# A two-layer fp32 kernel: step 0's product from unsplit operands, the second tile's scans moved to step 0, and a new order in step 10

**Profiler page.** The page is one execution under the profiler, slowest core; times in us unless marked ns, Lnnn a source line. Parts: engine busy times, 40 slices in busy tenths (PEclk is TensorE's granted clock), DMA queues, the critical chain, the costliest instruction groups (busy, mean ns, idle before and its releaser), DMA issues.

```text
span 1085.6 us, 12204 instructions
## 1 busy us (share of the span) xinstructions
PE 1055.1 (97%) x4626; PEld 875.3 (81%) x4626; DVE 957.4 (88%) x809; ACT 880.3 (81%) x887; POOL 251.8 (23%) x124
## 2 busy tenths in 40 slices
PE   7687999999999999999999999999999999999998
PEld 6566888888888888888888888888888888888887
DVE  6999899999998999999999999999999999887822
ACT  6878889788888788878888978888888888887664
POOL 2553222222221212121212121212121212121100
PEclk8999999999999999999999999999999999999999
DMA  8674310000000001001001000000000100000000
GB/s 245 119 160 73 58 40 18 1 22 34 4 20 20 20 10 30 20 10 30 20 1 39 20 0 20 21 20 20 20 20 11 30 20 1 1 20 1 1 20 19
DMA packets 21675, 34.14 MB, mean 31 GB/s; under 512 B 1393, under 2 KB 9841, under 8 KB 21617
## 3 DMA queue, kind: packets, MB, share of 16 engines
q0 software_dynamic: 10112, 12.58, 6.1%
q1 hardware_dynamic: 10944, 19.80, 5.7%
q10 hardware_dynamic: 560, 0.98, 0.3%
HBM read 27.14 MB, written 6.23 MB: 31 GB/s over the span
## 4 chain that ended last, share of the span: by engine, by line
PE 90%; DVE 4%; ACT 3%; issue 2%; DMA 1%; POOL 0%; ACTq 0%; DVEq 0%; POOLq 0%
PE h L267 44%; PE y L267 43%; PE y L329 3%; DVE g_hi L640 1%; DVE lin_sb L628 1%; DMA win_raw<-moe_w_in_dram 1%; DVE relu_sb L645 1%; ACT q_sb L493 0%; DVE q_sb L649 0%; ACT lin_sb L487 0%; DVE p_sb L633 0%; ACT q_sb L498 0%; PE h L300 0%; DVE p_sb L653 0%; DVE g_lo L655 0%
## 5 line engine op out<-in xcount | busy, mean ns | idle before, releaser
L770 POOL TENSOR_TENSOR g_lo<-relu_sb,g_hi 128x1024 fp32r<-128x1024 f32 (+1 forms) x86 | 205.8, 2393 | 722.1 <-ACT q_sb L493 689.8
L267 PE MATMUL h<-x_hi,win_hi 128*128 128x512 f32 (+1 forms) x764 | 297.7, 390 | 6.4 <-DVE p_sb L633 3.3
L267 PE MATMUL y<-g_hi,wout_hi 128*128 128x512 f32 (+1 forms) x724 | 282.4, 390 | 17.1 <-POOL g_lo L763 15.7
L267 PE MATMUL h<-x_lo,win_hi 128*128 128x512 f32 (+1 forms) x764 | 297.2, 389 | 0.0
L267 PE MATMUL h<-x_hi,win_lo 128*128 128x512 f32 (+1 forms) x764 | 297.1, 389 | 0.0
L267 PE MATMUL y<-g_lo,wout_hi 128*128 128x512 f32 (+1 forms) x724 | 281.5, 389 | 0.0
L267 PE MATMUL y<-g_hi,wout_lo 128*128 128x512 f32 (+1 forms) x724 | 281.4, 389 | 0.0
L470 ACT ACTIVATE relu_sb<-h 128x1024 f32<-128x1024 f32 (+1 forms) x96 | 97.9, 1020 | 160.4 <-PE h L267 144.5
L628 DVE TENSOR_TENSOR lin_sb<-lin_sb,h 128x1024 f32<-128x1024 f32 (+1 forms) x96 | 116.1, 1209 | 68.4 <-ACT q_sb L493 67.4
L267 PEld LDWEIGHTS y<-g_hi,wout_hi 128*128 128x128 f32 x724 | 136.8, 189 | 47.9 <-issue 18.4
L267 PEld LDWEIGHTS h<-x_hi,win_hi 128*128 128x128 f32 x764 | 144.1, 189 | 37.6 <-issue 7.6
(11 more groups left out here) (77 smaller groups left out, 1028.4 us busy)
## 6 DMA issues: line engine op xcount, KB each, us to landing
hid_sb<-x_dram SPq DMA_DIRECT2D x11, 512.0 KB, 3.7
gate_sb<-f_logit_dram SPq DMA_DIRECT2D x20, 256.0 KB, 2.6
out_dram<-y_sb SPq DMA_DIRECT2D x10, 512.0 KB, 2.8
wout_hi<-moe_w_out_dram POOLq DMA_DIRECT2D x7, 512.0 KB, 4.3
wout_lo<-moe_w_out_dram POOLq DMA_DIRECT2D x7, 512.0 KB, 7.0
win_hi<-moe_w_in_dram POOLq DMA_DIRECT2D x5, 512.0 KB, 4.4
win_lo<-moe_w_in_dram POOLq DMA_DIRECT2D x5, 512.0 KB, 7.5
win_raw<-moe_w_in_dram SPq DMA_DIRECT2D x2, 512.0 KB, 8.5
```

The costliest lines, as they stand in the source:

```text
L267: last = nc.tensor.matmul(dst, w[wi], m[mi], start=start and i == 0, stop=stop and i == 2)
L770: nc.gpsimd.tensor_tensor(lo, act2, hi.bitcast(F32), ALU.subtract).then_inc(g2lo_done, 1)
```

**Old kernel.**

| | kernel before |
|---|---|
| median of 3 runs | 1086.69 us |
| the profiled execution, own time / span | 1087.39 us / 1085.6 us |
| TensorE matmuls (PE), busy | 1055.1 us (97%) |
| VectorE (DVE), busy | 957.4 us (88%) |
| ScalarE (ACT), busy | 880.3 us (81%) |
| GpSimd (POOL), busy | 251.8 us (23%) |
| longest total wait of PE | 15.7 us, 6 times, for `g_lo` of L763 |

**Task.**

```python
f = lower_bound + (1 - lower_bound) * sigmoid(f_logit)
h_t = f_t * h_(t-1) + (1 - f_t) * x_t           # scan along 6080 tokens
h = scan @ w_in1                                # 256 -> 2048
P = a0 + a1*h + a2*h**2 + a3*h**3
Q = 1 + |b0|*|h| + |b1|*h**2
y = (P / (Q + 1e-6)) @ w_out1                   # 2048 -> 256
r = max(y @ w_in2, 0)                           # 256 -> 2048
out = (r * r) @ w_out2                          # 2048 -> 256
```

**Patch.**

- **Step 0's up1.** Its 12 matmuls on split operands become 4 matmuls in plain fp32, on the scan's output and the raw weights as loaded. Piece 0 is loaded in two halves, by two queues; half 1 (used in step 1) is split first, half 0 (used again only in step 8) is split later, on ScalarE in step 2 and GpSimd in step 3. The three `ahead` matmuls between are gone, and there are 13 ahead of the first product, for 15.
- **Tile 1's scans.** Its x is loaded into a buffer of its own, `x_second`, and its two scans run on VectorE one before step 0 and one in step 0. The gates of tile 1 are finished on ScalarE before step 0. `x1_rest(1)`, the low part of tile 1's x, moves two operations later within step 6.
- **Weight pieces.** Pieces 1 and 2 get their high part by a casting transfer and their low part on GpSimd; piece 3 is split wholly by transfers. VectorE's `round_piece` and `lo_piece` are gone.
- **Orders.** In step 1 ScalarE does `positive(0)` before `linear(1)`. In step 10 ScalarE does `x2_round(0)` before `linear(10)`, TensorE runs 10 matmuls on constant operands before up2's first, and VectorE, not GpSimd, makes the low part of the first squares, `g2_rest(0)`.

```diff
--- before.py
+++ after.py
@@ -20,7 +20,7 @@
-AHEAD, BETWEEN = 15, 3
+AHEAD, AHEAD_UP2 = 13, 10
@@ -62,7 +62,7 @@
-        with nc.sbuf_tensor("gate_first", [P, KD, TOK], F32) as gate_first:
+        with nc.sbuf_tensor("gate_first", [P, KD, TOK], F32) as gate_first, nc.sbuf_tensor("x_second", [P, KD, TOK], F32) as x_second:
...
@@ -145,11 +146,14 @@
-            return 3 if t == 1 else 5
+            return -1 if t == 1 else 5
             return (gate_first if t == 0 else y_sb if t == 2 else gate_sb)[:, k, 0:width(t)]
+        def hid_of(t):
+            return (x_second if t == 1 else hid_sb)[:, :, 0:width(t)]
@@ -163,10 +167,12 @@
         def g2_wait(eng, m):
-            if m >= LAST:
-                eng.wait_ge(g2lo_last, m + 1 - LAST)
+            if m == 0:
+                eng.wait_ge(g2lo_dve, 1)
+            elif m >= LAST:
+                eng.wait_ge(g2lo_dve, m + 2 - LAST)
             else:
-                need(eng, g2lo_done, m + 1)
+                need(eng, g2lo_pool, m)
@@ -176,23 +182,18 @@
-        HI_DVE, LO_DVE, LO_POOL = (1, 2, 3), (1,), (2, 3)
-        SPLIT = 1 + len(HI_DVE)
-        CAST_STEP, NEGATE_STEP, ADD_STEP = -SPLIT - 2, 1 - SPLIT, 2 - SPLIT
+        LO_POOL = (1, 2)
+        SPLIT = 1 + len(LO_POOL)
+        CAST_STEP, NEGATE_STEP, ADD_STEP = -1 - SPLIT, 1 - SPLIT, 1 - SPLIT
             return z[:, :, i * GC * P:(i + 1) * GC * P]
-        def hi_wait(eng, c):
-            eng.wait_ge(w_hi_dve, HI_DVE.index(c) + 1)
             if c == 0:
-                eng.wait_ge(w_lo_dve, 2)
-            elif c in LO_DVE:
-                eng.wait_ge(w_lo_dve, LO_DVE.index(c) + 3)
+                eng.wait_ge(w_lo_dve, 1)
@@ -214,6 +215,10 @@
+        def load_half(eng, i):
+            src, (_, _, raw) = piece_of(0)
+            eng.dma_start(first_half(raw, i), first_half(src, i)).then_inc(w_first_loaded[i], 16)
@@ -228,21 +233,29 @@
             def load_x(t):
-                if t > 1:
+                if t == 2:
+                    sp.wait_ge(up1_done, 1)
+                    for k in range(KD):
+                        sp.wait_ge(x1lo_first[k], 1)
+                    sp.wait_ge(carried, 2)
+                    sp.wait_ge(x_loaded, 16)
+                if t > 2:
                     sp.wait_ge(x1lo_ready, t - 1)
-                sp.wait_ge(carried, t + 1)
-                sp.dma_start(hid_sb[:, :, 0:width(t)], cols_of(t, x_cols)).then_inc(x_loaded, 16)
+                    sp.wait_ge(carried, t + 1)
+                sp.dma_start(hid_of(t), cols_of(t, x_cols)).then_inc(x_loaded, 16)
             x0_in(sp, 0)
-            for t in (1, 2):
-                for k in range(KD):
-                    gate_in(sp, t, k)
-                load_piece(sp, t)
-            for c in range(3, SPLIT):
+            load_half(sp, 1)
+            for k in range(KD):
+                gate_in(sp, 1, k)
+            load_x(1)
+            for k in range(KD):
+                gate_in(sp, 2, k)
+            for c in LO_POOL:
                 load_piece(sp, c)
-            load_x(1)
@@ -288,31 +301,20 @@
-            def ahead(count):
+            def ahead(count, some):
                 for _ in range(count):
-                    nc.tensor.matmul(y2[:, 0, :], g1[0][:, 0, 0, 0:P], g1[0][:, 0, 0, :], start=True, stop=True)
+                    nc.tensor.matmul(y2[:, 0, :], some[:, 0:P], some, start=True, stop=True)
-                def half(wi, xi, k):
+                pe.wait_ge(w_first_loaded[0], 16)
+                for k in range(KD):
+                    pe.wait_ge(scanned, k + 1)
                     for c in range(GC):
-                        last = nc.tensor.matmul(h1[:, c, 0:HEAD], win[0][wi][:, k, c * P:(c + 1) * P], x1[xi][:, k, 0:HEAD],
-                                                start=wi == xi == k == 0, stop=wi == 1 and k == KD - 1)
-                    return last
-                pe.wait_ge(w_hi_act, 1)
-                pe.wait_ge(x1hi_first[0], 1)
-                half(0, 0, 0)
-                ahead(BETWEEN)
-                pe.wait_ge(x1hi_first[1], 1)
-                half(0, 0, 1)
-                for k in range(KD):
-                    pe.wait_ge(x1lo_first[k], 1)
-                    half(0, 1, k)
-                pe.wait_ge(w_lo_dve, 1)
-                half(1, 0, 0)
-                half(1, 0, 1).then_inc(up1_done, 1)
+                        last = nc.tensor.matmul(h1[:, c, 0:HEAD], win[0][2][:, k, c * P:(c + 1) * P], hid_sb[:, k, 0:HEAD],
+                                                start=k == 0, stop=k == KD - 1)
+                last.then_inc(up1_done, 1)
@@ -336,6 +338,12 @@
                 weight_wait(0, n)
+                if n == 1:
+                    for k in range(KD):
+                        pe.wait_ge(x1lo_first[k], 1)
+                if n == STEPS:
+                    pe.wait_ge(w_lo_pool, len(LO_POOL) + 1)
@@ -355,10 +363,11 @@
                 weight_wait(2, m)
+                if m == 0:
+                    ahead(AHEAD_UP2, win[0][0][:, 0, TOK:2 * TOK])
+                    pe.wait_ge(num_done, STEPS + 2)
                     pe.wait_ge(x2lo_ready, t + 1)
-                if m == 0:
-                    pe.wait_ge(num_done, STEPS + 2)
...
@@ -407,7 +416,7 @@
             x0_in(act, 1)
-            load_piece(act, 0)
+            load_half(act, 0)
...
@@ -513,18 +522,21 @@
+            def x1_first(k):
+                act.wait_ge(scanned, k + 1)
+                act.activation(x1[0][:, k, 0:HEAD], hid_sb[:, k, 0:HEAD], ACT.Copy).then_inc(x1hi_first[k], 1)
                 tanh_gate(0, k)
-            act.wait_ge(coef_ready, 1)
-            for k in range(KD):
+                act.wait_ge(coef_ready, 1)
                 affine_gate(0, k)
-            for i in range(2):
-                round_half(i)
-            for k in range(KD):
-                act.wait_ge(scanned, k + 1)
-                act.activation(x1[0][:, k, 0:HEAD], hid_sb[:, k, 0:HEAD], ACT.Copy).then_inc(x1hi_first[k], 1)
+            round_half(1)
+            x1_first(0)
                 tanh_gate(1, k)
+            x1_first(1)
+            for k in range(KD):
+                affine_gate(1, k)
@@ -540,8 +552,10 @@
                     absolute(n)
+                    positive(n - 1)
                     linear(n)
-                    reciprocal(n - 1)
+                    logarithm(n - 1)
+                    power(n - 1)
@@ -551,8 +565,8 @@
                     positive(n - 1)
+                    x2_round(0)
                     linear(n)
-                    x2_round(0)
@@ -574,8 +588,8 @@
                     negate_piece(n - NEGATE_STEP)
-                if n in (2, 3):
-                    affine_gate(1, n - 2)
+                if n == 2:
+                    round_half(0)
@@ -597,7 +611,7 @@
             def scan(t, k):
-                hid, f = hid_sb[:, k, 0:width(t)], gate_of(t, k)
+                hid, f = hid_of(t)[:, k, :], gate_of(t, k)
...
@@ -643,6 +657,9 @@
                     nc.vector.scalar_tensor_tensor(out=rest, in0=q, scalar=Q_ONE, in1=hi.bitcast(F32), op0=ALU.add, op1=ALU.mult).then_inc(back_done, 1)
+                    if n == STEPS - 3:
+                        x1_rest(1)
@@ -656,24 +673,14 @@
                 act2, hi, lo = square_of(m), g2[0][:, m % 2, :, 0:wide(m)], g2[1][:, m % 2, :, 0:wide(m)]
-                dve.wait_ge(down2_done, m - 1)
+                need(dve, down2_done, m - 1)
                 dve.wait_ge(square_done, m + 1)
-                nc.vector.tensor_tensor(lo, act2, hi.bitcast(F32), ALU.subtract).then_inc(g2lo_last, 1)
-            def round_piece(c):
-                hi, _, raw = piece_of(c)[1]
-                dve.wait_ge(w_loaded[c], 16)
-                nc.vector.tensor_copy(hi, raw).then_inc(w_hi_dve, 1)
+                nc.vector.tensor_tensor(lo, act2, hi.bitcast(F32), ALU.subtract).then_inc(g2lo_dve, 1)
                 hi, lo, raw = (first_half(z, i) for z in piece_of(0)[1])
-                dve.wait_ge(w_hi_act, i + 1)
-                nc.vector.tensor_tensor(lo, raw, hi.bitcast(F32), ALU.subtract).then_inc(w_lo_dve, 1)
-            def lo_piece(c):
-                hi, lo, raw = piece_of(c)[1]
-                hi_wait(dve, c)
+                dve.wait_ge(w_hi_act, 1)
@@ -690,22 +697,14 @@
                 nc.vector.tensor_tensor(x1[1][:, k, 0:HEAD], hid_sb[:, k, 0:HEAD], x1[0][:, k, 0:HEAD].bitcast(F32), ALU.subtract).then_inc(x1lo_first[k], 1)
-            for i in range(2):
-                lo_half(i)
             keep_state(0)
-            round_piece(1)
-            lo_piece(1)
-            round_piece(2)
+            lo_half(1)
+            scan(1, 0)
                     numerator(n)
-                if n == 0:
-                    round_piece(3)
-                if n == STEPS - 2:
-                    x1_rest(1)
...
@@ -728,9 +727,16 @@
         def _(pool):
+            def lo_half(i):
+                hi, lo, raw = (first_half(z, i) for z in piece_of(0)[1])
+                pool.wait_ge(w_hi_act, 2)
```

(48 more changed lines are left out.)

**Effect.** New time over old: 0.9942, so faster.

| | before | after |
|---|---|---|
| median, runs | 1087.06 us, 4 | 1080.31 us, 4 (1079.8 to 1080.67) |
| ratio, 95% interval | | 0.9942 (0.9929 to 0.9954) |
| profiled execution, own time / span | 1087.39 / 1085.6 us | 1080.37 / 1078.6 us |
| mean granted TensorE clock | 0.992 | 0.996 |

The kernel became 6.75 us faster by the medians; the two profiled spans differ by 7.0 us. First the start, in the timeline of all engines of the changed kernel; these lines answer to the earlier trace rows.

What follows compares the result with a forecast made beforehand. VectorE sets the pace before 100 us, TensorE is busy unbroken from about 102 us, so VectorE's gains move the end almost one for one: 2.2 + 3.7 + 1.3 - 0.9 = 6.3 us, so 1080.4 us, range 1077.5 to 1083.8.

Steps and rivals of the forecast that it cites:

- The start: Step 0: ScalarE's `linear` begins near 13 us instead of 15.26 us, as plain operands finish TensorE's product sooner; gain 2.2 us.
- GpSimd's part coming late: A weight part from GpSimd comes late and pushes back TensorE's unbroken stretch; about 1089 us, slower given 0.04.
- The scans: Tile 1's two VectorE scans leave steps 3 and 4 for waits before step 0 and between steps 0 and 1; gain 3.7 us.
- The waits: VectorE's 0.60 us before tile 1's `x_lo` and 0.88 us before layer two's `x_lo` should go; gain 1.3 us.
- less 0.9 us: Cost set against the gains: `g2_rest(0)` on VectorE and GpSimd's later weight parts, together about 0.9 us.
- The way to end slower: Late GpSimd weight part, or ten extra matmuls at half clock before up2's first, delays TensorE; about 1089 us, slower given 0.04.

**Why the total was right, and which steps were not.**

**Main cause.** The gain is work and hold-ups taken out of VectorE's chain in the first 110 us, and the largest part is tile 1's two scans, moved out of steps 3 and 4. With them back there the kernel took 1082.9 us, 2.7 us more by the ratios (0.9967 for 0.9942). Second is the order around step 10: with its three changes undone the kernel took 1082.1 us, 1.8 us more by the medians and 1.7 us by the spans. With step 0's product from split operands again it took 1080.8 us, 0.5 us more, which the runs do not resolve. If these add, they make about 5 of the 6.75 us; the rest was not run alone. By the starts of VectorE's steps the 7.09 us are 0.70 us by step 2, 3.44 us in steps 3 and 4, 0.95 us by step 7, and 2.0 us from there to step 12. The 0.95 us fall where tile 1's low part of x now comes two passes later and VectorE no longer waits 0.60 us for it; that is read from the two traces.

**What bounds the kernel.** The prediction said that VectorE sets the pace up to about 100 us, that TensorE is busy without a break after that, and that what VectorE gains moves the end almost one for one. Right: VectorE's step 12 began 7.09 us earlier and the span is 7.0 us shorter, and in each of the six altered kernels the start of step 12 and the span moved by the same amount, within 0.1 us. But it is not VectorE's chain alone that fixes the end: at step 12 VectorE already waits 2.13 us, and with GpSimd making the low part of the first squares again step 11 began only 0.17 us later while the end came 0.9 us later, as TensorE waited 0.7 us for `g_lo`.

**The start: 2.2 us forecast.** The step was right and hardly any of the gain was kept. VectorE began step 0 2.17 us earlier, and ScalarE's pass came at 13.11 us for the 13 us forecast. But step 1 began 0.29 us later than before. The earlier start put the scan's first pass beside GpSimd's 2.35 us subtraction for weight piece 1, and the pass took 2.54 us instead of 0.68. With the product from split operands instead, step 0 began 2.08 us later, the pass took 0.69 us again, and the kernel took 1080.8 us for 1080.3. With the low part of piece 1 made by VectorE and not by GpSimd, the pass took 0.68 us and the plain product was worth 2.1 us of span. The prediction had feared GpSimd's part coming late, not its running at the same time.

**The scans: 3.7 us forecast.** Steps 3 and 4 gave 3.44 us. That the second scan would fill a wait between steps 0 and 1 was true of the length of the wait: with the scans back in steps 3 and 4 it was 1.91 us, for 1.92 us of scan. What the scan did cost came from the 1.86 us by which its first pass was held up: without it step 1 began 2.12 us earlier, of which 1.04 us were left at step 2. Start and scans together were forecast as 5.9 us and gave 4.14 us by step 5.

**The waits: 1.3 us, less 0.9 us.** This term was too small by 2.6 us: from step 5 to step 12 the gain grew by 2.95 us, for 0.4 us forecast. The step that failed is `g2_rest(0)`, the low part of the first squares on VectorE, which the prediction set down as a cost, together with GpSimd's later weight parts. It does cost VectorE 1.08 us, but it takes GpSimd's subtraction away from VectorE's passes. In the kernel before, the first squares' subtraction and the pass beside it were these, in GpSimd's and VectorE's timelines:

```profile
96.87 2.13 POOL L770 TENSOR_TENSOR g_lo<-relu_sb,g_hi 128x896 fp32r<-128x896 f32 x1 [11.11 <-ACT relu_sb L482]
```

```profile
97.03 3.05 DVE L649 SCALAR_TENSOR_TENSOR q_sb<-q_sb,g_hi 128x1024 f32<-128x1024 f32 x1
```

The same pass takes 1.22 us in the changed kernel, and TensorE no longer waits 0.9 us for the `g_lo` that follows it. With this part alone put back the kernel took 1081.0 us, 0.7 us more by the medians and 0.9 us by the spans. So it gained 0.7 to 0.9 us where a cost of up to 0.9 us was forecast. The two waits, 0.60 and 0.88 us, add up to 1.48 us, for which the prediction gave 1.3 us without a reason. The first stands for 0.95 us of gain. The second is gone, but VectorE now waits 0.70 us for ScalarE at the start of step 10, so from step 7 to step 10 only 0.32 us came of it. Its use lies further on, as up2's operands come earlier for TensorE: with all of step 10's changes undone TensorE waited 3.2 us for them, and the span grew by 1.7 us. The earlier rounding on ScalarE and the ten matmuls were not altered alone.

So it is luck that 1080.4 us forecast and 1080.31 us measured agree so well, as two errors nearly cancel: 1.8 us too much from the start and the scans, 2.6 us too little from the waits. The 0.8 us between them are the difference of the 6.3 us forecast and the 7.1 us that VectorE gained; the medians differ by 6.75 us, and the kernel before took 1087.06 us in these runs, where the forecast started from 1086.69 us. One cause stands behind much of both, VectorE held up while GpSimd works; the change walks into it in step 0 and out of it in step 9's quotient. Step 10's quotient meets GpSimd in both kernels (2.40 us before, 2.79 us after, for 1.28 us), but VectorE has to wait for TensorE soon after it anyway, 2.86 and 2.13 us at step 12.

**The way to end slower.** The prediction feared the ten extra matmuls at half clock ahead of up2's first. They ran in 2.43 us at full clock, while up2's operands were not yet ready (VectorE ended them at 83.62 us, the ten matmuls at 83.76 us).

The Trainium skill, page "SBUF — State Buffer", section "SBUF: two separate sides", says that a VectorE operation with two SBUF inputs and a GpSimd operation that reads SBUF take turns at one shared port pair, each for its whole instruction. The traces agree: the held passes (2.54, 3.05, 3.16, 2.37 us) read two SBUF operands, began after GpSimd's subtraction had begun, and ended 0.55 to 1.1 us after it was done. With step 0's product from split operands, a pass that reads `h` from PSUM took its usual 1.14 us although GpSimd's subtraction (17.25 to 19.62 us) lay over it.

**What to carry to other kernels.**

Before an operation is moved earlier on VectorE, look at what GpSimd does in that stretch: a pass with both operands in SBUF is held until GpSimd's is done, and a gain of 2 us at the start can vanish in one such meeting. Put GpSimd's work beside passes that read PSUM, or give it to VectorE where that costs less than the hold-up and the value that TensorE waits for can go first. A total that comes out right proves no term of the sum; compare the start of each step in both traces.

**What the runs showed of the hardware.**

- VectorE's hold-up depends on the operands. In the eight traces of this case 19 passes with both operands in SBUF began while GpSimd subtracted, and each ended a fixed time after it, by shape: 0.55 us for 128x512 (a pass of 0.68 us otherwise), 0.95 or 0.96 us for 128x896 (1.15 us) and 1.08 or 1.09 us for 128x1024 (1.22 to 1.28 us). In each trace over 190 passes that read `h` or `y` from PSUM ran beside GpSimd's subtractions, and none took over 1.28 us.
- Plain fp32 matmuls of 448 columns came at about 0.9 us each (two between 9.95 and 11.72 us), for 0.20 us of a matmul on split operands, both at a granted clock of 1.00. The Trainium skill, page "FP8 and Floating Point Precision", section "TensorE Precision Notes", counts four passes for true fp32; the ratio of 4.5 is near that. Four of these replaced twelve; they ended at 11.72 us, and ScalarE took up their result only at 13.11 us.
- With TensorE idle for 3.2 us ahead of up2's first, the granted clock was 0.66 in the next 5 us stretch; in the six kernels with ten matmuls on constants in that gap and `x2_round(0)` ahead of `linear(10)` it stayed at 1.00 there. Neither of the two was altered alone.
